# Attention, routed experts and a dense layer on one core: another order of the full-array groups, of a block's weight load, and of the blocks of one tile

**Profiler page.** The page is one execution under the profiler, slowest core; times in us unless marked ns, Lnnn a source line. Parts: engine busy times, 40 slices in busy tenths (PEclk is TensorE's granted clock), DMA queues, the critical chain, the costliest instruction groups (busy, mean ns, idle before and its releaser), DMA issues.

```text
span 555.7 us, 9360 instructions
## 1 busy us (share of the span) xinstructions
PE 518.4 (93%) x3143; PEld 425.4 (77%) x3144; DVE 289.0 (52%) x561; ACT 260.8 (47%) x556; POOL 114.1 (21%) x161
## 2 busy tenths in 40 slices
PE   3898998998899999999489999999999999999996
PEld 2476776986688888877378888888888888888885
DVE  2776788476345235337437426825624744642731
ACT  4486778534234335357346435604634632643610
POOL 6216603322220600513031000013000014000002
PEclk9997999799799999999789999999999999999999
DMA  9999659109663730756944540423144045040001
GB/s 206 228 222 223 167 149 359 57 2 342 187 134 114 205 136 9 240 204 207 302 172 151 192 175 14 145 81 154 44 183 151 4 185 189 0 151 0 0 19 57
DMA packets 79133, 80.00 MB, mean 144 GB/s; under 512 B 47488, under 2 KB 49536, under 8 KB 79104
## 3 DMA queue, kind: packets, MB, share of 16 engines
q1 hardware_dynamic: 71440, 63.34, 38.7%
q0 software_dynamic: 4384, 13.13, 7.4%
q10 hardware_dynamic: 3280, 3.15, 1.7%
HBM read 68.32 MB, written 11.29 MB: 143 GB/s over the span
## 4 chain that ended last, share of the span: by engine, by line
PE 71%; DMA 3%; DVE 2%; issue 1%; POOL 1%; ACT 1%; POOLq 0%; SPq 0%; ACTq 0%; DVEq 0%
PE psum L1527 12%; PE psum L1528 11%; PE psum L1529 11%; PE psum L1489 11%; PE psum L1491 11%; PE psum L1490 11%; PE psum L1431 2%; DMA y_rows<-y_sb,home_idx 1%; DMA x_rows_sb<-x_rows,token_of_slot 1%; DMA x_rows_sb<-y_rows 1%; POOL x_rows_sb L583 1%; DVE w_lo L1014 0%; POOL y_rows L606 0%; PE psum L1509 0%; PE psum L1508 0%
## 5 line engine op out<-in xcount | busy, mean ns | idle before, releaser
L1527 PE MATMUL psum<-w_hi,h_hi 128*128 128x512 f32 x296 | 118.3, 400 | 3.8 <-DVE h_lo L1261 3.8
L1529 PE MATMUL psum<-w_hi,h_lo 128*128 128x512 f32 x296 | 117.0, 395 | 0.0
L1528 PE MATMUL psum<-w_lo,h_hi 128*128 128x512 f32 x296 | 116.9, 395 | 0.0
L1489 PE MATMUL psum<-xT_hi,w_hi 128*128 128x512 f32 (+1 forms) x288 | 111.4, 387 | 1.8 <-DVE xT_lo L1019 1.8
L1491 PE MATMUL psum<-xT_hi,w_lo 128*128 128x512 f32 (+1 forms) x288 | 110.6, 384 | 0.0
L1490 PE MATMUL psum<-xT_lo,w_hi 128*128 128x512 f32 (+1 forms) x288 | 110.5, 384 | 0.0
L1009 DVE TENSOR_TENSOR w_lo<-w_raw,w_hi 128x512 fp32r<-128x512 f32 x84 | 53.7, 687 | 38.6 <-ACT w_hi L779 38.6
L826 ACT ACTIVATE h_small<-psum 128x512 f32<-128x512 f32 x48 | 28.7, 598 | 87.6 <-PE psum L1491 87.6
L1527 PEld LDWEIGHTS psum<-w_hi,h_hi 128*128 128x128 f32 x296 | 56.7, 192 | 15.7 <-DVE h_lo L1261 4.2
L1202 DVE TENSOR_TENSOR h_full<-psum,h_small 128x512 f32<-128x512 f32 x48 | 33.2, 691 | 63.9 <-ACT h_small L826 60.4
L1529 PEld LDWEIGHTS psum<-w_hi,h_lo 128*128 128x128 f32 x296 | 56.5, 191 | 12.0
(11 more groups left out here) (206 smaller groups left out, 592.4 us busy)
## 6 DMA issues: line engine op xcount, KB each, us to landing
w_raw<-in_moe_w_in SPq DMA_DIRECT2D x12, 1024.0 KB, 6.7
w_raw<-in_moe_w_out SPq DMA_DIRECT2D x6, 2048.0 KB, 8.3
w_raw<-in_moe_w SPq DMA_DIRECT2D x10, 1024.0 KB, 6.8
w_raw<-in_moe_w SPq DMA_DIRECT2D x5, 2048.0 KB, 8.3
x_rows_sb<-y_rows SPq DMA_DIRECT2D x12, 256.5 KB, 7.8
q_nat<-in_q SPq DMA_DIRECT2D x12, 256.0 KB, 5.3
x_rows<-x_cur ACTq DMA_DIRECT2D x12, 256.0 KB, 4.1
vw_first<-in_v SPq DMA_DIRECT2D x10, 192.0 KB, 5.4
```

What stands on the lines that cost most here:

```text
L1489: mm(h, w1_hi[:, c, cols], xT_hi[:, c, 0:n], start=(c == 0), stop=False)
L1527: mm(y_ps[s % 2], h_hi[:, c, rows], w2_hi[:, c, :], start=(c == 0), stop=False)
L1528: mm(y_ps[s % 2], h_hi[:, c, rows], w2_lo[:, c, :], start=False, stop=False)
L1529: last = mm(y_ps[s % 2], h_lo[:, c, rows], w2_hi[:, c, :], start=False, stop=(c == KF - 1))
```

**Timings so far.**

- time, median of 3: 554.48 us (552.15 to 555.29)
- the profiled execution: its own time, its span: 557.46 us, 555.7 us
- TensorE matmul, busy: 518.4 us (93%)
- VectorE, ScalarE, GpSimd busy: 289.0, 260.8, 114.1 us
- attention: 0 to about 103 us
- routed experts: about 103 to 286 us
- dense layer: about 286 us to the end
- blocks of one tile (two, the last ones): 241.5 to 257, 258 to 283 us
- granted clock, 40 to 50 and 50 to 60 us: 0.84, 0.81
- granted clock, 100 to 110 us: 0.75
- granted clock, 140 to 150 us: 0.71
- granted clock, 270 to 280 us: 0.67
- wait of transposes of x (L1411) for x: 2.3 us, two times

**Computes.**

```python
# q, k, v: (2, 8, 768, 64); x has 1536 rows of 512 columns
k_sum = k.reshape(B, H, 24, 32, D).max(axis=3)        # blocks of 32 keys
v_sum = v.reshape(B, H, 24, 32, D).mean(axis=3)
scores = concat([where(|i - j| < 16, scale * q @ k.T, -1e9),
                 scale * q @ k_sum.T + log(32)])
attn = softmax(scores) @ concat([v, v_sum])

logits = x @ w_gate                                   # x: attn as (1536, 512); 8 experts
e = argmax(logits); g = softmax(logits)[e]
x = g * (maximum(x @ w1[e], 0) @ w2[e])               # w1 512 x 1024, w2 1024 x 512
h = x @ w_in                                          # 512 x 2048
out = maximum(0.01 * h, h) @ w_out                    # 2048 x 512
```

**Change tried.** In attention: transposes of x and the logits come a unit later, and stand together with those of P, K and q ahead of the scores; K's transposes write a bank of scores in place of the bank of q. In the experts: the second weights of the first later block are loaded once the rows of blocks 0 and 1 are gathered; in a block of one tile the hidden rows of the first half are transposed ahead of the last three products of the second half, the splits of weights and rows are put in another order, the next block's last rows are transposed in the midst of the second product, and the stores of the three empty tiles come ahead of the real one. GpSimd waits for fills_ready, since it now reads used_tiles.

```diff
-        kt_ps = [psum[:, kt_banks[m % 4] if m < PIECES else 3, 0:KHALF] for m in range(B * PIECES)]
+        kt_ps = [psum[:, kt_banks[m % 4] if m < PIECES else s_first_bank[(m - PIECES + K_STEP + 1) % 2], 0:KHALF]
+                 for m in range(B * PIECES)]
+        x_of = {(2 * t + 2 if t == QT - 1 else 2 * t + 3): t for t in range(T - 1)}
+        logits_of = {(2 * t + 3 if t == QT - 1 else 2 * t + 4): t for t in range(T - 2)}
# SyncE, the block after the first
             sp.wait_ge(w2_lo_ready, KF)
+            for s in range(SUB):
+                sp.wait_ge(rows_gathered[s], 16 * (2 if s < SUB0 else 1))
             load_w2(next_e)
# GpSimd, scatter(j); store(s) is the indirect store of tile s
-                for s in range(SUB):
-                    pool.wait_ge(y_ready, j * SUB + s + 1)
-                    pool.sem_inc(wait_over, 1)
+                with pool.If(used < 2):
+                    for s in range(1, SUB):
+                        store(s)
+                pool.wait_ge(y_ready, j * SUB + 1)
+                pool.sem_inc(wait_over, 1)
+                store(0)
+                with pool.If(used > 1):
+                    for s in range(1, SUB):
+                        pool.wait_ge(y_ready, j * SUB + s + 1)
+                        pool.sem_inc(wait_over, 1)
+                        store(s)
# ScalarE, attention; a block of one tile
-                if g == 0 and t >= 1:
-                    copy_xT(t - 1)
-                    store_x(t - 1)
+                if n in x_of:
+                    copy_xT(x_of[n])
+                    store_x(x_of[n])
-            def relu_tile(u):
+            def tile_hidden(u):
                 for f in range(KD):
                     split_w2(u, f)
                 for i in range(2):
-                    act.wait_ge(h_done, KF * u + 2 * i + 2)
+                    act.wait_ge(h_done, KF * u + KD * i + 2)
                     nc.scalar.activation(h_full[:, i, :], h_ps[i], ACT.Relu).then_inc(h_hi_ready, 2)
-                    for f in range(KD + 2 * i, KD + 2 * i + 2):
-                        split_w2(u, f)
-
-            def round_tile(u):
-                for i in range(2):
-                    act.wait_ge(h_done, KF * u + KD + 2 * i + 2)
+                    split_w2(u, KD + 2 * i)
+                    act.wait_ge(h_done, KF * u + KD * i + KD)
                     nc.scalar.copy(h_hi[:, KD * i:KD * i + KD, 0:P],
                                    h_ps[2 + i].rearrange("p (f t) -> p f t", t=P)).then_inc(h_hi_ready, 2)
+                    split_w2(u, KD + 2 * i + 1)
# VectorE: tile_hidden in the same manner (five splits of w2, then the two halves)
# TensorE, second batch's K
                 if b:
-                    pe.wait_ge(q_ready, 2 + (m - PIECES + K_STEP) // 2)
-                    pe.wait_ge(vsum_ready, 2)
-                before = m if b else m - 3
-                if before >= 1:
-                    pe.wait_ge(ksum_maxed, before)
+                    pe.wait_ge(s_masked, m - PIECES + K_STEP + 2)
+                elif m >= 4:
+                    pe.wait_ge(ksum_maxed, m - 3)
# TensorE, scores(n)
+                if K_STEP <= n - 3 < MEAN_STEP:
+                    pe.wait_ge(ksum_maxed, PIECES + n - 2 - K_STEP)
# TensorE, the loop over units
                 transpose_p(n)
                 if K_STEP <= n < MEAN_STEP:
                     transpose_k(PIECES + n - K_STEP)
+                if n in logits_of:
+                    gate_logits(logits_of[n])
+                if n in x_of and x_of[n] != QT - 1:
+                    transpose_x(x_of[n])
+                if g == 1 and t + 2 < T:
+                    transpose_q(t + 2)
                 if n + 2 < UNITS:
                     scores(n + 2)
-                if g == 0 and t >= 1:
-                    transpose_x(t - 1)
-                if g == 1 and t >= 1:
-                    gate_logits(t - 1)
-                if g == 1 and t + 2 < T:
-                    transpose_q(t + 2)
+                if n in x_of and x_of[n] == QT - 1:
+                    transpose_x(x_of[n])
...
             transpose_first(2, KD)
+            gate_logits(T - 2)
# TensorE, a block of one tile
+            def transpose_hidden(u, i):
+                pe.wait_ge(h_hi_ready, KF * u + KD * i + 2)
+                for f in range(KF // 2):
+                    last = nc.tensor.transpose(h_ps[2 + i][:, f * P:(f + 1) * P], h_full[:, i, f * P:(f + 1) * P], ident[:])
+                last.then_inc(h_done, 2)
             def first_of_tile(u, x):
...
                         if i == 0:
                             pe.wait_ge(xT_lo_ready, KD * x + c + 1)
+                        elif c == KD - 1:
+                            transpose_hidden(u, 0)
...
                     with pe.If(used < 2):
-                        transpose_hidden(j)
+                        transpose_hidden(j, 1)
                     second_part(j, 0, 0, KF // 2)
+                    with pe.If(j + 1 < n_blocks):
+                        with pe.If(used < 2):
+                            transpose_rows(j + 1, rows_gathered, j + 2, 2, KD)
```

More of the change, by code:

```diff
@@ L602, in scatter, with store @@
                 pool.wait_ge(home_idx_ready, j)
-                for s in range(SUB):
-                    pool.wait_ge(y_ready, j * SUB + s + 1)
-                    pool.sem_inc(wait_over, 1)
+                def store(s):
                     pool.indirect_dma_start(
@@ L609, in scatter @@
                     ).then_inc(y_stored, 16)
+                used = pool.value_load(used_tiles[0:1, ds(j, 1)], min_val=1, max_val=SUB)
+                with pool.If(used < 2):
[9 more added lines that the diff above has]
+                        store(s)
             tt = nc.gpsimd.tensor_tensor
@@ L668, in _ @@
             n_blocks = pool.value_load(plan[0:1, MAXB:MAXB + 1], min_val=2, max_val=MAXB)
+            pool.wait_ge(fills_ready, 1)
             with pool.Fori(1, MAXB) as j:
@@ L899, in _ @@
                     with act.If(used < 2):
-                        relu_tile(j)
-                    with act.If(used < 2):
-                        round_tile(j)
+                        tile_hidden(j)
                     for i in range(KD):
@@ L905, in _ @@
                     split_rows(j + 1, 0, 2)
+                    with act.If(used < 2):
+                        split_w1(j + 1, KD)
+                        split_w1(j + 1, KD + 1)
+                        split_rows(j + 1, 2, KD)
+                        split_w1(j + 1, KD + 2)
+                        split_w1(j + 1, KD + 3)
                     keep_tile(j, 0, j)
-                    split_rows(j + 1, 2, KD)
                     with act.If(used > 1):
+                        split_rows(j + 1, 2, KD)
                         for s in range(1, SUB):
@@ L917, in _ @@
                         act.sem_inc(y_ready, SUB - 1)
-                        for i in range(KD, KF):
-                            split_w1(j + 1, i)
             with act.Fori(0, GROUPS) as g:
@@ L1153, in _ @@
                 t, g = divmod(n, 2)
-                if g == 0 and t >= 2 and n != ROUTE_STEP:
-                    keep_logits(t - 2)
                 if n >= 1:
                     normalise(n - 1)
+                if n in logits_of and n != ROUTE_STEP - 1:
+                    keep_logits(logits_of[n])
                 if K_STEP <= n < MEAN_STEP:
@@ L1180, in _ @@
                     split_w1(0, n - W1_STEP)
-            keep_logits(T - 2)
             split_rows(0, 0, 2, xt_first_ps, ROWS0)
@@ L1184, in _ @@
             split_rows(0, 2, KD, xt_first_ps, ROWS0)
+            keep_logits(T - 2)
             def rest_of_hidden(u, f):
@@ L1257, in _, with tile_hidden @@
             n_blocks = dve.value_load(plan[0:1, MAXB:MAXB + 1], min_val=2, max_val=MAXB)
-            def rest_of_tile(u):
+            def tile_hidden(u):
+                for f in range(KD + 1):
+                    split_w2(u, f)
                 for i in range(2):
-                    dve.wait_ge(h_hi_ready, KF * u + KD + 2 * i + 2)
+                    dve.wait_ge(h_hi_ready, KF * u + KD * i + KD)
                     tt(h_lo[:, KD * i:KD * i + KD, 0:P], h_ps[2 + i].rearrange("p (f t) -> p f t", t=P),
                        h_hi[:, KD * i:KD * i + KD, 0:P].bitcast(F32), ALU.subtract).then_inc(h_lo_ready, KD)
+                    split_w2(u, KD + 2 * i + 1)
+                    if i == 0:
+                        split_w2(u, KD + 2)
             dve.wait_ge(fills_ready, 1)
@@ L1270, in _ @@
                     with dve.If(used < 2):
[L1271 to L1274, removed]
+                        tile_hidden(j)
                     for i in range(KD):
                         split_w1(j + 1, i)
-                    split_rows(j + 1, 0, KD)
-                    for i in range(KD, KF):
-                        split_w1(j + 1, i)
+                    split_rows(j + 1, 0, 2)
+                    with dve.If(used > 1):
+                        split_rows(j + 1, 2, KD)
```

(15 more changed lines are left out.)

**Estimate beforehand.** TensorE, busy for 93% of the span, was taken to set the end almost everywhere; gains of 3 us (attention), 4 us (first later block) and 8.5 us (blocks of one tile) sum to 15.5 us, so 539 us, range 531 to 548.

**Outcome.** New time over old: 0.9915, so faster.

The changed kernel takes 551.24 us (median of 11 runs, 547.32 to 560.21), the kernel before, in the same series, 555.56 us (552.15 to 558.50). The ratio is 0.9915, with a 95% interval of 0.9887 to 0.9943: a gain of 4.7 us, not of 15.5 us.

What follows compares the result with a forecast made beforehand.

Steps and rivals of the forecast that it cites:

- the new order of attention: Attention: one turn fewer per unit and part of a wait for x, less K's softmax waits; taken as 3 us gained.
- About 22 units at 0.16 us give 3.5 us: Attention: each unit saves one idle step of TensorE between 64-row and full-array products, 3.5 us in all.
- a 2.3 us wait for x: Attention: part of this TensorE wait was to go, since transposes of x come a unit later.
- The first later block: Experts: holding the 2 MB load of weights back shortens the wait for gathered rows and the slow-clock stretch; 4 us gained.
- The wait for gathered rows: First later block: of TensorE's 4.4 us wait, 2 us were to be left.
- half of the loss at the low clock: First later block: slow products behind the wait cost some 2.3 us; half of that stretch was to remain.
- Blocks of one tile: Experts: waits for h_lo, the wait for stored rows and lost clock shrink; 8.5 us gained.
- the waits for h_lo: Blocks of one tile: these 3.8 us of waits mostly go through early transposes and splits of the first half; 3 us.
- the load of the dense layer's rows: Blocks of one tile: starts some 6 us earlier; about 3 us of the 5.2 us wait and 2.5 us of clock gained.
- The strongest way to a slower kernel: Attention: eight K-transpose units wait 14 us more for softmax, clock costs 6 us; 560 us; slower by over 0.5%: chance 0.04.

**Why the prediction was wrong.**

The forecast was 15.5 us less (539 us, 531 to 548); measured was a ratio of 0.9915 (0.9887 to 0.9943), 4.7 us less, at a median of 551.24 us. The direction was right, the size three times too large. The main cause: the new order of attention, forecast to give 3 us, costs time. Alone it made the kernel slower by 1.0% (561.93 us against 555.59 us, ratio 1.0064 to 1.0131). The rest of the change alone gave 8.2 us (ratio 0.9852, 0.9827 to 0.9877), where 12.5 us were forecast; with the new order of attention on top, 4.7 us are left of it, 3.5 us less. So of the 10.8 us that are missing, 6.5 us are attention's and 4.3 us the experts' part's, where the blocks of one tile fell short.

**Attention, 3 us forecast, 5.4 us lost alone and 3.5 us on top of the rest.** The step that failed is that each unit saves a turn between 64-row and full-array products: "About 22 units at 0.16 us give 3.5 us". It took TensorE as what sets the pace of attention, because it is busy for most of it. Five units with K transposes did get 1.2 us shorter in all (17.0 to 15.8 us). In the later units without K hardly anything was saved: units 10 to 16 took 18.4 us before and 18.3 us after. And the 1.2 us were waited away: one tile's q is issued at 36 us and can be used some 12 us later in either order, with the DMA share at 0.97 to 1.25 meanwhile. TensorE came to it sooner and waited 2.6 us (3.3 us with the attention part alone) instead of 1.2 us, with the scores now behind that wait. The clock fell in this place before too (0.50 and 0.79 in 48 to 52 and 52 to 56 us). With the attention part alone it stayed low for longer (0.57 and 0.50), in the changed kernel's profile it did not (0.67 and 0.90); so this part of the loss comes in some executions and not in others.

The end of attention is longer in all six profiles with the new order that are read here: from unit 10 to the first expert product 47.2 to 47.6 us in place of 45.6 us. The forecast wanted part of a 2.3 us wait for x to go; the waits for x ahead of the products with v add up to 3.4 us instead. VectorE reaches its work for x late. The timeline of VectorE in the changed kernel:

```profile
95.63 0.66 DVE L997 SCALAR_TENSOR_TENSOR s_sb<-psum,mask 128x480 f32<-128x480 f32 x1 [1.64 <-PE psum L1387]
96.33 0.65 DVE L1001 TENSOR_REDUCE s_max<-s_sb 128x4 f32<-128x480 f32 x1
96.90 0.15 DVE L1120 SCALAR_TENSOR_TENSOR spare<-pair,spare_row 128x3 f32<-128x3 f32 x1
97.08 0.16 DVE L1122 TENSOR_TENSOR home_of_slot<-spare,first_seat 128x3 int32<-128x3 f32 x1
97.16 0.68 DVE L1031 TENSOR_TENSOR w_lo<-w_raw,w_hi 128x512 fp32r<-128x512 f32 x1
97.94 0.16 DVE L1006 TENSOR_SCALAR den<-psum 128x4 f32<-128x4 f32 x1
98.14 0.18 DVE L1008 RECIPROCAL rden<-den 128x4 f32<-128x4 f32 x1
98.35 0.42 DVE L1020 TENSOR_TENSOR x_cur<-psum,rden 128x256 f32<-128x256 f32 x1
```

It waits 1.64 us for scores, then does the softmax and other work, and only then x_cur, for which TensorE waits 2.3 us. A wait of 2.2 to 2.3 us stands here in three of the six profiles; the others have shorter ones and lose as much. That this queue is the cause was argued from the trace and not shown: with only the scores put ahead of the transposes of x and q and the logits again the kernel took 554.40 us (ratio 0.9928, 0.9888 to 0.9969), no better than the changed one. Which of the others costs it, the x a unit later, the logits or K in the banks of the scores, stays open. That the arrival of loads carries the difference between the orders is what the medians speak for, but it isn't shown: with one q load sent ahead of a load of 1.5 MB, new and old order (each with the experts' part) gave 0.9868 and 0.9865, against 0.9915 and 0.9852 without, but the traces of these two kernels are still 4.9 us apart in attention. Nor do the traces hold the whole loss: in the changed kernel's own profile, attention from its first unit to the first expert product took 81.8 us, against 82.0 us before and 85.8 us with the attention part alone. That attention lost is known from the times.

The Trainium skill, TensorEngine Tiling (Array Packing), section Key Properties, says that a change of the tiling mode drains TensorE. The trace agrees so far as an idle step of 0.16 us stood at such a turn in the kernel before; no run here measures the drain by itself.

**The first later block, 4 us forecast, 5.3 us measured.** Right in mechanism, a little small. The wait for gathered rows fell from 4.4 to 1.9 us, as forecast; the clock did not fall at all (1.00 in 136 to 150 us against 0.76), where half of the loss at the low clock was expected to stay. With the load of the second weights not held back, and all else as changed, the wait was 5.0 us, the clock 0.76, and the kernel took 0.0110 more of the time before (ratio 1.0025 against 0.9915). The weights that land later cost nothing: the next stretch took 90.7 us in both. The Trainium skill, DMA: Bandwidth & Descriptors, section Issuing engines are not separate DMA queues, says that DMAs from different engines run on the same 16 DMA engines and interleave; the runs agree, since with a load from SyncE not held back TensorE waited 5.0 us, and with it held back 1.9 us, for a gather sent from GpSimd.

**Blocks of one tile, 8.5 us forecast, 4.0 us there and 1.5 us of it given back.** Two steps were mis-sized. The first: 3 us were to come from the waits for h_lo, the lower part of the hidden rows, by transposing the first half of them early. These waits went, but in their place came a wait of 2.4 us for the next block's split rows, whose transposes now stand in the midst of the second product while VectorE still splits weights. VectorE at that place, and the wait, in the changed kernel:

```profile
247.65 2.49 DVE L1031 TENSOR_TENSOR w_lo<-w_raw,w_hi 128x512 fp32r<-128x512 f32 x4
250.06 1.28 DVE L1041 TENSOR_TENSOR xT_lo<-psum,xT_hi 128x512 fp32r<-128x512 f32 x2
```

```profile
250.80 1.54 PE L1463 MATMUL psum<-ident,x_rows_sb 128*128 128x128 f32 x6 [2.38 <-DVE xT_lo L1041]
```

With the old order in these blocks and all else as changed, the stretch from their first product to the first dense product took 41.5 us against 40.4 us: the new order gave 1.1 us of its 3. The waits for the relu, 2.3 us where 0.3 us had been, are not its work, as they stood at 2.2 us with the old order too; what made them is open.

The second: the load of the dense layer's rows was to start some 6 us earlier once the empty tiles are stored first. By the clock of the whole kernel it did (265.5 against 271.8 us), but by luck: 3.6 us of that had been gained ahead of these blocks. Counted from their first product, the load went out only some 2.6 us earlier (26.3 against 28.9 us). The early stores by themselves, with the old order, brought it 6.6 us forward (22.3 us); the new order makes the first block's result 3.8 us later. With the stores put back alone this stretch took 5.5 us more and the kernel 554.99 us, so they do carry the gain here. And behind the rows the first dense product waits 3.6 us for its split weights (1.8 us for split rows before), and the fall of the clock moved into the first dense products (0.57 in 278 to 282 us): the dense layer took 271.3 us in place of 269.8 us. I had taken the wait for rows as the last one; shortening it uncovered the next.

**The strongest way to a slower kernel** named the K transposes and softmax as what could cost 14 us in attention. In units 2 to 7 these transposes cost nothing (15.8 us against 17.0 us); attention did lose, but not there.

**What to carry to other kernels.**

A busy share near 100% on the engine that sets the end does not say that the engine sets the pace of each stretch: look for the window where the DMA share stands at 1 and one load takes twice its usual time, and ask what the engine meets there when it comes sooner. A gain ahead of a late load is waited away there, and should not be booked. Putting work that doesn't need the load ahead of the wait did not help here by itself: with the scores ahead of it the kernel took 554.40 us. When a transfer starts earlier, count from the start of its own stretch, or what was gained before is booked twice. When a wait at the end of a chain is shortened, read the next wait behind it before its whole length is booked as gain, and count the clock as part of each wait.

**What the runs showed of the hardware.**

- An idle time of 1.9 us (for gathered rows) left the clock at 1.00, one of 4.4 to 5.0 us in the same place came with 0.76 over the same 14 us (136 to 150 us); the hold was worth about twice the wait it took away (6.1 us against 3.1 us). The length of the wait doesn't settle it alone: in the kernel before, behind one of 1.2 us, for q, the clock stood at 0.50 in 48 to 52 us.
- A q load of 256 KB that takes 5.3 us to land in the median took 11.6 to 12.4 us in the middle of attention, in three kernels, with the DMA share at 0.97 to 1.25.
- Where the clock falls in the first 60 us differed from run to run without any change of the code there: the start of unit 0 came 8.6 to 9.0 us after the first q transposes in some profiles and 10.2 to 10.6 us after them in others (21.5 to 23.6 us from the start). The first expert product, which came 1.6 us later in the changed kernel (105.2 against 103.6 us), had 1.8 us of that from the start of unit 0, so single profiles of this kernel don't settle differences of 2 us.
